# Attention products on tiles of 64 rows and 64 columns, even and odd pairs of heads in two neighbouring banks

## The chip, the cores and the metric

One core of one Trainium2 chip. The metric is the device time of one execution in microseconds; the time of before is the median of three executions. The engines are TensorE (PE, its weight loads shown apart as PEld), VectorE (DVE), ScalarE (ACT), GpSimd (POOL) and SyncE (SP), which here only issues DMAs.

## The reference, cut to what matters

```
# 4 batches, 8 heads, 768 tokens, 48 channels a head
f = 1 / (1 + exp(-f_logit))
for t in range(768):
    state = f[t][:, None] * state + outer(k[t], v[t])      # 48 x 48 for every head
    y[t] = q[t] @ state
x = y, heads side by side: (3072, 384)
x = relu(x @ w_in)**2 @ w_out                              # first layer, 384 -> 2048 -> 384
h = x @ w2_in;  out = (h * tanh(softplus(h))) @ w2_out     # second layer, the same sizes
```

## The kernel before, in words

**The two layers.** Tokens are worked in 6 chunks of 512 columns (128 tokens of each batch), the 2048 inner channels in 16 tiles of 128. For each chunk and tile (96 steps for each layer) `products_up` (L1104) does 9 products of 128x128 weights with 512 columns and `products_down` (L1121) 9 more; every value is split into a high and a low part, hence three products for one. In the first layer ScalarE and VectorE square and split the result (`squares` L574 to L579, `g1_lo` L860). A loop counter k runs over the steps; in iteration k TensorE does `up1(k)` and `down1(k - 2)`, nine products each, then what attention needs. Layer one is k = 0 to 95, layer two starts at k = 96.

**Attention.** It is cut into 24 jobs, j = 4 * chunk + batch, of 128 tokens. The 8 heads are 4 pairs n, the even head on partitions 0 to 47 and the odd one on 64 to 111. A job j >= 4 has four kinds of product, all of plain fp32 numbers, for which the trace shows two matmul records and two weight loads for each product written:
- from the state (L1072): the state before the block times the queries, 12 products of 112x32 weights and 128 columns;
- from the values (L1076): masked scores times values, 16 of 128x32 weights and 128 columns, added to the first in the same bank;
- increments (L1094): keys times values, what the block adds to the state, 16 of 128x32 or 128x16 weights and 48 columns;
- scores (L1046) of the next job: 16 of 48x64 weights, 8 with 128 columns and 8 with 64. They stand on four tiles of the array: rows from 0 or 64, columns from 0 or 64 (`tile_position`). The other three stand on four tiles of all 128 rows and 32 columns.

**The order.** It is written out by hand. `begin[j]` gives the iteration in which the scores of job j are made: 3, 6, 9, 11, 14, 18, 22 and so on, every fourth iteration from 14. `job(k, after, ahead)` says which job a step belongs to. In iteration k = begin[j + 1] TensorE ends with one stretch of attention: `values(j)`, `increments(j)`, `scores(j + 1)`. In iteration k + 1 ScalarE copies the result out as the high part of the first layer's input (`x1_hi`, L558), VectorE brings the state up to date (`state`, L830 and L837), makes the low part (`x1_lo`, L849), masks the scores (`mask`, L787 and L789), and then does `g1_lo(k + 1)`. For jobs 4 to 7 TensorE also transposes the keys one iteration ahead (`keys`, L1024); for jobs 8 to 19 VectorE does it (`keys_turned`, L797). Jobs 20 to 23 have no increments. GpSimd multiplies keys (L490, L491) and L495.

**Banks.** PSUM has 8 banks of 512 columns. `ps_h(t)`, the result of `up1(t)`, alternates between banks 0 and 1; scores use 2 and 3, the result of attention 4, `products_down` 5, 6 and 7; the increments of job j go to the bank in which `up1(k)` of their iteration has been, so they wait until ScalarE has copied it out (`r1_ready`).

**Waits that touch this.** `values` waits for `s_ready` (the state of job j - 4) and `a_out` (mask of j). `up1(k)` two iterations after a stretch waits for `s_ready` of that stretch's job (its bank), and the first `up1` of a chunk for `xs_split` of all its jobs. The last job of a chunk has its stretch two iterations before that `up1`.

## Time and profile before

| | us |
|---|---|
| median of three runs (877.71 to 878.88) | 877.78 |
| the profiled execution, its own time | 877.24 |
| its span, first to last instruction | 875.5 |
| TensorE busy | 866.9 (99%) |
| VectorE, ScalarE, GpSimd busy | 661.9, 586.3, 63.1 |
| granted clock of TensorE, mean | 1.000, the upper of its two levels, 2.4 GHz |

The span runs from the first to the last instruction; the profiled execution's own time has 1.74 us around it. A busy TensorE is not one at its peak, as records overlap. A record's duration runs from its start to its result; what one costs in a stream is the distance to the next start.

### The profile page before, as it was taken

The page shows a single profiled execution, that of the slowest core. Times are in us where ns is not written, and L with a number is a line of the kernel's source. Part 1 is how long each engine was busy: PE and PEld are TensorE (multiplying, and loading weights), DVE is VectorE, ACT ScalarE, POOL GpSimd, SP SyncE. Part 2 cuts the span into 40 slices and gives each one's busy share as a digit, 9 for nine tenths or more (in the row PEclk, how much of TensorE's full clock was granted, in tenths as well). Part 3 has the DMA queues.
Part 4 walks back from the last instruction along what each step waited for, and adds up shares of the span by engine and source line. Part 5 has one row for each costly group of instructions (what it writes and reads, how often), then busy time and mean ns, then how long its engine had stood idle before and what let it go on. Part 6 is the DMA issues. An engine that isn't in the chain of part 4 may idle for free.

```text
span 875.5 us, 16300 instructions
## 1 busy us (share of the span) xinstructions
PE 866.9 (99%) x6218; PEld 718.7 (82%) x6218; DVE 661.9 (76%) x1246; ACT 586.3 (67%) x1010; POOL 63.1 (7%) x72
## 2 busy tenths in 40 slices
PE   8999999999999999999999999999999999999998
PEld 7788888888888888888888888888888888888886
DVE  6978777777777775431343899998898898898886
ACT  5876554555455555444576887887877877877874
POOL 1222111111111111100000000000000000000000
PEclk9999999999999999999999999999999999999999
DMA  9644221122112112100333201101101101100001
GB/s 265 203 156 130 65 82 45 45 95 69 51 45 81 45 45 81 36 1 2 109 97 102 73 19 36 37 1 37 37 0 37 37 1 36 37 1 1 37 1 37
DMA packets 25090, 50.62 MB, mean 58 GB/s; under 512 B 2674, under 2 KB 3442, under 8 KB 25010
## 3 DMA queue, kind: packets, MB, share of 16 engines
q1 hardware_dynamic: 25010, 49.56, 18.0%
q8 instruction: 50, 0.82, 0.4%
q14 instruction: 30, 0.25, 0.1%
HBM read 40.11 MB, written 9.44 MB: 57 GB/s over the span
## 4 chain that ended last, share of the span: by engine, by line
PE 99%; ACT 1%; issue 0%; POOL 0%; ACTq 0%; POOLq 0%
PE ps L1104 45%; PE ps L1121 45%; PE ps L1076 3%; PE ps L1046 2%; PE ps L1072 2%; PE ps L1094 1%; PE ps L1199 0%; PE ps L1030 0%; PE ps L1024 0%; ACT work L518 0%; PE ps L1021 0%; ACT work L522 0%; ACT work L512 0%; ACT work L553 0%; ACT work L597 0%
## 5 line engine op out<-in xcount | busy, mean ns | idle before, releaser
L1104 PE MATMUL ps<-xs,w_hi 128*128 128x512 f32 x1152 | 357.9, 392 | 0.0
L1104 PEld LDWEIGHTS ps<-xs,w_hi 128*128 128x128 f32 x1152 | 214.2, 188 | 44.9 <-issue 0.2
L1104 PE MATMUL ps<-xs,w_lo 128*128 128x512 f32 x576 | 224.1, 389 | 0.0
L1121 PE MATMUL ps<-g_hi,w_hi 128*128 128x512 f32 x576 | 224.1, 389 | 0.0
L1121 PE MATMUL ps<-g_lo,w_hi 128*128 128x512 f32 x576 | 224.1, 389 | 0.0
L1121 PE MATMUL ps<-g_hi,w_lo 128*128 128x512 f32 x576 | 224.1, 389 | 0.0
L860 DVE TENSOR_TENSOR g_lo<-gb,g_hi 128x512 fp32r<-128x512 f32 x96 | 74.8, 779 | 139.9 <-ACT gb L579 139.5
L574 ACT ACTIVATE rb<-ps 128x512 f32<-128x512 f32 x96 | 57.3, 597 | 169.0 <-PE ps L1104 169.0
L1104 PEld LDWEIGHTS ps<-xs,w_lo 128*128 128x128 f32 x576 | 108.1, 188 | 22.7
L1121 PEld LDWEIGHTS ps<-g_hi,w_hi 128*128 128x128 f32 x576 | 108.1, 188 | 22.5
L1121 PEld LDWEIGHTS ps<-g_lo,w_hi 128*128 128x128 f32 x576 | 108.1, 188 | 22.4
L1121 PEld LDWEIGHTS ps<-g_hi,w_lo 128*128 128x128 f32 x576 | 108.1, 188 | 22.4
L605 ACT ACTIVATE work<-ps 128x512 f32<-128x512 f32 x96 | 56.7, 591 | 41.8 <-PE ps L1104 40.5
L623 ACT ACTIVATE g_hi<-work 128x512 fp32r<-128x512 f32 x96 | 60.3, 629 | 28.8 <-DVE work L888 28.3
L616 ACT ACTIVATE work<-work,quarter 128x512 f32<-128x512 f32 x96 | 69.6, 725 | 3.1
L892 DVE TENSOR_TENSOR g_lo<-work,g_hi 128x512 fp32r<-128x512 f32 x96 | 65.7, 684 | 7.5 <-ACT g_hi L623 7.4
L881 DVE SCALAR_TENSOR_TENSOR work<-work 128x512 f32<-128x512 f32 x96 | 66.5, 693 | 3.3
L888 DVE TENSOR_TENSOR work<-work,ps 128x512 f32<-128x512 f32 x96 | 65.9, 687 | 3.3
L871 DVE SCALAR_TENSOR_TENSOR work<-work 128x512 f32<-128x512 f32 x96 | 65.7, 685 | 0.0
L878 DVE SCALAR_TENSOR_TENSOR work<-work 128x512 f32<-128x512 f32 x96 | 65.7, 684 | 0.0
L618 ACT ACTIVATE work<-work 128x512 f32<-128x512 f32 x96 | 60.8, 633 | 3.0
L577 ACT ACTIVATE g_hi<-rb 128x512 fp32r<-128x512 f32 x96 | 60.7, 632 | 3.1
(84 smaller groups left out, 782.9 us busy)
## 6 DMA issues: line engine op xcount, KB each, us to landing
work<-fkq SPq DMA_DIRECT2D x68, 224.0 KB, 3.6
stage<-w SPq DMA_DIRECT2D x24, 384.0 KB, 3.1
work<-v_tok SPq DMA_DIRECT2D x22, 256.0 KB, 3.9
x_scratch<-yo SPq DMA_DIRECT2D x6, 768.0 KB, 4.2
xs<-x_scratch SPq DMA_DIRECT2D x6, 768.0 KB, 4.5
out<-work SPq DMA_DIRECT2D x17, 256.0 KB, 2.1
yo<-w SPq DMA_DIRECT2D x8, 384.0 KB, 4.7
work<-f_tok SPq DMA_DIRECT2D x4, 224.0 KB, 3.2
```

The source lines that it names most:

```text
L577: nc.scalar.activation(g_hi[:, t % 4, :], rb[:, :], ACT.Square).then_inc(s_["g1_hi"], 1)
L616: nc.scalar.activation(rb2[:, i, :], sb2[:, i, :], ACT.Ln, bias=quarter[:, 0:1]).then_inc(s_["l2_ready"], 1)
L618: nc.scalar.activation(rb2[:, i, :], rb2[:, i, :], ACT.Exp, scale=-1.0).then_inc(s_["p2_ready"], 1)
L623: nc.scalar.activation(g_hi[:, t % 4, :], gb2[:, t % 2, :], ACT.Copy).then_inc(s_["g2_hi"], 1)
L860: nc.vector.tensor_tensor(g_lo[:, t % 4, :], gb[:, t % 2, :], g_hi[:, t % 4, :].bitcast(F32), ALU.subtract).then_inc(s_["g1_ready"], 1)
L871: nc.vector.scalar_tensor_tensor(out=sb2[:, i, :], in0=sb2[:, i, :], scalar=QUARTER, in1=rb2[:, i, :], op0=ALU.add, op1=ALU.mult).then_inc ...
L878: nc.vector.scalar_tensor_tensor(out=r, in0=sb2[:, i, :], scalar=-2.0, in1=r, op0=ALU.add, op1=ALU.mult).then_inc(s_["r2_ready"], 1)
L881: nc.vector.scalar_tensor_tensor(out=r, in0=r, scalar=SCALE, in1=zb[:, t % 4, :], op0=ALU.mult, op1=ALU.mult).then_inc(s_["ratio2_ready"], 1)
L888: nc.vector.tensor_tensor(gb2[:, i, :], rb2[:, i, :], ps_h2(t), ALU.mult).then_inc(s_["g2_raw"], 1)
L892: nc.vector.tensor_tensor(g_lo[:, t % 4, :], gb2[:, t % 2, :], g_hi[:, t % 4, :].bitcast(F32), ALU.subtract).then_inc(s_["g2_ready"], 1)
L1104: ins = nc.tensor.matmul(bank, w[:, f, k * P:(k + 1) * P], xs[:, half, part, k, :], start=k == 0 and i == 0, stop=k == KT - 1 and i == 2)
L1121: ins = nc.tensor.matmul(ps[:, 5 + d, :], w[:, f, cols], g[:, slot, :], start=f == 0 and i == 0, stop=f == NF - 1 and i == 2)
```

## The change

Every attention product of jobs 4 to 23 now stands on the same four tiles of 64 rows and 64 columns as the scores. The state is kept with 64 columns a pair of heads instead of 96, the values come in a new layout with 144 columns a pair (the DMA for a job is 288 KB instead of 256). Products whose 128 rows (tokens) went through in one are cut in two halves of 64 rows; the second half of the values' product only covers the 64 later queries. Products of even pairs write to one bank and those of odd pairs to the one beside it: banks 3 and 4 or 4 and 5. `ps_h` alternates between 3 and 5, `products_down` has 6, 7 and 2, scores 0 and 1. A stretch of TensorE (`stretch`) is: from_state turn 0, increments half 0, values half 0, first half of the next scores, from_state turn 1, increments half 1, values half 1, second half of the scores. The two row tiles change banks between the turns; `first_halves_done` stands between. ScalarE copies the result out in five pieces (`x1_rows`) and rounds it (`x1_hi`), VectorE adds what lies in the second part of each bank (`x1_lefts`), adds the increments in three pieces (`state_added`), makes the low part from SBUF and decays the state in one piece. `mask` goes ahead of these on VectorE. Cut to its core (jobs 0 to 3 keep the old form of product, `first_values` and `first_increments`, in other banks):

```diff
-    DS = 2 * D
+    L = D - Q
+    DS = 2 * Q
+    DP = 2 * DS + L
...
+    UP = [3, 5]
+    DOWN = [6, 7, 2]
     PAR = [(0, D), (GAP, R)]
-    ROWS = [(0, GAP), (GAP, R)]
...
-            return 5 if j in (1, 3) else 2
+            return 6 if j in (1, 3) else 0
         def k_bank(j):
-            return j % 2 if j < B else 4
+            return UP[j % 2] if j < B else 4
         def y_bank(j):
-            return (4, 7, 2, 5)[j] if j < B else 4
+            return (4, 2, 0, 6)[j]
...
-        def kv_bank(j):
-            return (3, 3, 6, 6)[j] if j < B else begin[j + 1] % 2
...
+            return ps[:, (1, 1, 7, 7)[j], at:at + NP * D].rearrange("p (n c) -> p n c", c=D)
+        def lower_bank(j):
+            return min(4, UP[begin[j + 1] % 2])
+        def half_bank(j, odd):
+            return lower_bank(j) + odd
+        def ps_head(j, n, e):
+            at = DS * (n // 2)
+            return ps[at:at + DS, half_bank(j, n % 2), C * e:C * e + C]
+        def ps_added(j, n, e):
+            at = 2 * C + D * (n // 2)
+            return ps[GAP * e:GAP * e + D, half_bank(j, n % 2), at:at + D]
+        def ps_both(j, at, size):
+            low = lower_bank(j)
+            return ps[:, low:low + 2, at:at + size]
+        def main_place(n, e):
+            return (2, 2 * (n // 2) + 1 - n % 2) if e else (n % 2, 2 * (n // 2) + 1)
+        def left_place(n):
+            return n % 2, 2 * (n // 2)
...
-            return ps[:, t % 2, :]
+            return ps[:, UP[t % 2], :]
         def ps_h2(t):
-            return ps[:, t % 5, :]
+            return ps[:, (3, 5, 0, 1, 4)[t % 5], :]
...
+        def key_cols(j, n, e):
+            at = (D - D * e if turned(j) else GAP * e)
+            return ktT[:, j % 2, n, at:at + D]
         def turned(j):
             return TURNED <= j < NJ - B
         def v_rows(j):
-            return gb[:, j - 2, :].rearrange("p (h c) -> p h c", c=DV) if j in (2, 3) else vb[:, j % 2, :, :]
+            v = gb[:, j - 2, :] if j in (2, 3) else vb[:, j, 0:H * DV]
+            return v.rearrange("p (h c) -> p h c", c=DV)
+        def v_block(j, n, e):
+            at = DP * n + (DS + L) * e
+            return vb[:, j % 2, at:at + DS]
+        def v_moved(j, n, e):
+            at = DP * n + (Q if e == 0 else DS + 2 * L)
+            return vb[:, j % 2, at:at + D]
...
+            def x1_rows(j):
+                act.wait_ge(s_["y_done"], j + 1)
+                wait(act, s_["xs_split"], j if j > B else 0)
+                nc.scalar.activation(raw[:, 0:2, :], ps_both(j, 0, C), ACT.Copy, scale=-1.0)
+                for n in range(NP):
+                    d, q = main_place(n, 1)
+                    ins = nc.scalar.activation(raw[Q * q:Q * q + Q, d, :], ps_head(j, n, 1)[Q:DS, :], ACT.Copy, scale=-1.0)
+                ins.then_inc(s_["raw_rows"], 1)
             def x1_hi(j):
-                act.wait_ge(s_["y_done"], j + 1)
                 wait(act, s_["h1_done"], NF * (j // B - 1))
-                nc.scalar.activation(xs[:, j // B % 2, 0, :, tokens(j)], ps_y(j), ACT.Copy, scale=-1.0).then_inc(s_["xs_hi"], 1)
+                x = xs[:, j // B % 2, 0, :, tokens(j)]
+                if j < B:
+                    act.wait_ge(s_["y_done"], j + 1)
+                    nc.scalar.activation(x, ps_y(j), ACT.Copy, scale=-1.0).then_inc(s_["xs_hi"], 1)
+                else:
+                    act.wait_ge(s_["raw_ready"], j - B + 1)
+                    nc.scalar.activation(x, raw[:, :, :], ACT.Copy).then_inc(s_["xs_hi"], 1)
...
+            for q in range(4):
+                nc.vector.memset(lefts[Q * q:Q * q + Q, :], float(q % 2 - 1)).then_inc(s_["set_up"], 1)
+            dve.wait_ge(s_["set_up"], 6)
...
+            STATE = [(PAR[0], (Q, DS), (0, Q)), (PAR[0], (0, L), (Q, D)), (PAR[1], (L, DS), (0, D))]
+            def state_added(j):
+                dve.wait_ge(s_["kv_done"], j + 1)
+                dve.wait_ge(s_["raw_ready"], j - B + 1)
+                now = st[:, j % B, :, :].rearrange("p (i o) c -> p o i c", o=2)
+                add = ps_both(j, 2 * C, 2 * D).rearrange("p o (i c) -> p o i c", c=D)
+                for (lo, hi), (to, end), (a, b) in STATE:
+                    new = now[lo:hi, :, :, to:end]
+                    ins = nc.vector.tensor_tensor(new, new, add[lo:hi, :, :, a:b], ALU.add)
+                ins.then_inc(s_["s_added"], 1)
             def state(j):
-                if j >= NJ - B:
-                    return
-                dve.wait_ge(s_["kv_done"], j // 2 * 2 + 2 if j < B else j + 1)
-                if j == 0:
-                    dve.wait_ge(s_["st_zeroed"], 3)
-                new = [st[lo:hi, j % B, :, D * par:D * par + D] for par, (lo, hi) in enumerate(ROWS)]
-                add = [ps_kv(j)[lo:hi, :, :] for lo, hi in ROWS]
-                if j >= B:
-                    for par in range(2):
-                        ins = nc.vector.tensor_tensor(new[par], new[par], add[par], ALU.add)
-                    ins.then_inc(s_["s_added"], 1)
+                dve.wait_ge(s_["pc_ready"], j + 1)
+                if j < B:
+                    dve.wait_ge(s_["kv_done"], j // 2 * 2 + 2)
+                    if j == 0:
+                        dve.wait_ge(s_["st_zeroed"], 3)
+                    for (lo, hi), (to, end), (a, b) in STATE:
+                        decayed = pc[lo:hi, j % 4, :].unsqueeze(2).to_broadcast([hi - lo, NP, b - a])
+                        ins = nc.vector.scalar_tensor_tensor(out=st[lo:hi, j % B, :, to:end], in0=ps_kv(j)[lo:hi, :, a:b], scalar=-1.0,
+                                                             in1=decayed, op0=ALU.mult, op1=ALU.mult)
+                    ins.then_inc(s_["s_ready"], 1)
+                else:
                     dve.wait_ge(s_["s_added"], j - B + 1)
-                    add = new
-                dve.wait_ge(s_["pc_ready"], j + 1)
-                for par, (lo, hi) in enumerate(ROWS):
-                    end = pc[lo:hi, j % 4, :].unsqueeze(2).to_broadcast([hi - lo, NP, D])
-                    ins = nc.vector.scalar_tensor_tensor(out=new[par], in0=add[par], scalar=-1.0, in1=end, op0=ALU.mult,
-                                                         op1=ALU.mult)
-                ins.then_inc(s_["s_ready"], 1)
+                    now = st[0:R, j % B, :, :]
+                    end = pc[0:R, j % 4, :].unsqueeze(2).to_broadcast([R, NP, DS])
+                    nc.vector.scalar_tensor_tensor(out=now, in0=now, scalar=-1.0, in1=end, op0=ALU.mult,
+                                                   op1=ALU.mult).then_inc(s_["s_ready"], 1)
...
+            def x1_lefts(j):
+                dve.wait_ge(s_["raw_rows"], j - B + 1)
+                x = raw[:, 0:2, :]
+                nc.vector.scalar_tensor_tensor(out=x, in0=ps_both(j, C, C), scalar=lefts[:, 0:1], in1=x,
+                                               op0=ALU.mult, op1=ALU.add).then_inc(s_["raw_ready"], 1)
             def x1_lo(j):
                 dve.wait_ge(s_["xs_hi"], j + 1)
                 x = xs[:, j // B % 2, :, :, tokens(j)]
+                if j >= B:
+                    nc.vector.tensor_tensor(x[:, 1, :, :], raw[:, :, :], x[:, 0, :, :].bitcast(F32),
+                                            ALU.subtract).then_inc(s_["xs_split"], 1)
+                    return
...
-                if (j := job(k, 1, -1)) is not None:
-                    state(j)
-                    x1_lo(j)
                 if (j := job(k, 1, 0)) is not None:
                     mask(j)
+                if (j := job(k, 1, -1)) is not None:
+                    x1_lefts(j)
+                    if j < NJ - B:
+                        state_added(j)
+                    x1_lo(j)
+                    if j < NJ - B:
+                        state(j)
...
-                    pe.wait_ge(s_["xs_split"], j - 1 if j > B + 1 else 1)
+                    pe.wait_ge(s_["xs_split"], 1)
+                    if j > B + 1:
+                        pe.wait_ge(s_["s_added"], j - B - 1)
...
-            FROM_STATE = [(h // 4, h % 4, h // 2, 2 * Q * (h % 2)) for h in range(H)]
-            FROM_STATE += [(2, n, n, Q) for n in range(NP)]
...
+            def from_state(j, turn):
+                for i in range(2):
+                    for e, (lo, hi) in enumerate(PAR):
+                        n = 2 * i + (e + turn) % 2
+                        nc.tensor.matmul(ps_head(j, n, e), st[lo:hi, j % B, n, :], qb[lo:hi, j % 3, n, :], start=turn == 0,
+                                         stop=False, skip_group_check=True, tile_position=(lo, DS * i))
+            def increments(j, half):
+                for i in range(2):
+                    for e in range(2):
+                        for lo in (0, HC):
+                            n = 2 * i + (lo // HC + half) % 2
+                            ins = nc.tensor.matmul(ps_added(j, n, e), key_cols(j, n, e)[lo:lo + HC, :], v_moved(j, n, e)[lo:lo + HC, :],
+                                                   start=False, stop=half == 1, skip_group_check=True, tile_position=(lo, GAP * e))
+                return ins
+            def values(j, half):
+                for e in range(2):
+                    for i in range(2):
+                        for lo in (0, HC):
+                            n = 2 * i + (lo // HC + half) % 2
+                            ins = nc.tensor.matmul(ps_head(j, n, e)[:, HC * half:C], v_block(j, n, e)[lo:lo + HC, :],
+                                                   am[lo:lo + HC, j % 2, e, n, HC * half:C], start=False, stop=half == 1,
+                                                   skip_group_check=True, tile_position=(lo, DS * i))
+                return ins
+            def stretch(j):
+                pe.wait_ge(v_in[j % 2], 16 * (j // 2))
+                if j < TURNED - 1:
+                    pe.wait_ge(s_["kT_out"], j + 2)
+                wait(pe, s_["raw_ready"], j - B)
+                wait(pe, s_["s_added"], min(j, NJ - B) - B)
+                if j == B:
+                    pe.wait_ge(s_["xs_split"], 1)
+                pe.wait_ge(s_["s_ready"], j - B + 1)
+                pe.wait_ge(s_["r1_ready"], begin[j + 1] + 1)
+                from_state(j, 0)
+                if turned(j):
+                    pe.wait_ge(s_["kT_turned"], j - TURNED + 1)
+                if j < NJ - B:
+                    increments(j, 0)
+                pe.wait_ge(s_["a_out"], j + 1)
+                values(j, 0).then_inc(s_["first_halves_done"], 1)
+                if j + 1 < NJ:
+                    scores_ready(j + 1)
+                    scores_half(j + 1, 0)
+                pe.wait_ge(s_["first_halves_done"], j - B + 1)
+                from_state(j, 1)
+                if j < NJ - B:
+                    increments(j, 1).then_inc(s_["kv_done"], 1)
+                values(j, 1).then_inc(s_["y_done"], 1)
+                if j + 1 < NJ:
+                    scores_half(j + 1, 1).then_inc(s_["a_done"], 1)
...
-                    pe.wait_ge(s_["s_ready"], min(j + 1, NJ - B))
+                    pe.wait_ge(s_["s_added"], min(j + 1, NJ - B) - B)
+                    pe.wait_ge(s_["raw_ready"], j - B + 1)
...
+                if job(k, 0, 0) == B:
+                    scores(B)
                 if (j := job(k, 0, -1)) is not None:
-                    values(j)
-                    increments(j)
-                if (j := job(k, 0, 0)) is not None:
-                    scores(j)
...
+    def blocks(a):
+        a = a.transpose(0, 2, 1, 3).reshape(b, s, h // 2, 2, d)
+        out = np.zeros((b, s, h // 2, 144), np.float32)
+        out[..., 0:16] = out[..., 64:80] = a[..., 0, 32:48]
+        out[..., 32:64] = a[..., 0, 0:32]
+        out[..., 96:112] = a[..., 1, 32:48]
+        out[..., 112:144] = a[..., 1, 0:32]
+        out = out.reshape(b, s // P, 2, P // 2, h // 2, 144)
+        out[..., 1::2, :] = out[:, :, ::-1, :, 1::2, :]
+        return out.reshape(b, s, h // 2 * 144)
```

## Rows read from the trace of the kernel before

**Rows 1.** The page: busy time by engine, the granted clock, the chain that ended last.

```profile
PE 866.9 (99%) x6218; PEld 718.7 (82%) x6218; DVE 661.9 (76%) x1246; ACT 586.3 (67%) x1010; POOL 63.1 (7%) x72
...
PEclk9999999999999999999999999999999999999999
...
PE 99%; ACT 1%; issue 0%; POOL 0%; ACTq 0%; POOLq 0%
```

**Rows 2.** All waits of TensorE's matmuls: us in total, times, longest.

```profile
PE ps L1199 <- POOL ident L476: 2.5, 1, 2.5
PE ps L1094 <- ACT work L553: 1.4, 1, 1.4
PE ps L1076 <- issue: 1.3, 2, 0.7
```

**Rows 3.** TensorE in order of time around one stretch: start, us, line, form, records.

```profile
192.52 0.39 PE L1121 MATMUL ps<-g_lo,w_hi 128*128 128x512 f32 x1
192.74 0.39 PE L1121 MATMUL ps<-g_hi,w_lo 128*128 128x512 f32 x1
193.06 0.86 PE L1072 MATMUL ps<-work 112*32 112x128 f32 x24
193.74 1.06 PE L1076 MATMUL ps<-work 128*32 128x128 f32 x32
194.62 0.53 PE L1094 MATMUL ps<-work 128*32 128x48 f32 x32
195.07 0.90 PE L1046 MATMUL ps<-work 48*64 48x128 f32 x32
...
195.56 0.41 PE L1046 MATMUL ps<-work 48*64 48x64 f32 x16
195.90 0.73 PE L1104 MATMUL ps<-xs,w_hi 128*128 128x512 f32 x2
```

**Rows 4.** The same for job 22, which has no increments.

```profile
386.18 0.86 PE L1072 MATMUL ps<-work 112*32 112x128 f32 x24
386.86 1.06 PE L1076 MATMUL ps<-work 128*32 128x128 f32 x32
387.85 0.90 PE L1046 MATMUL ps<-work 48*64 48x128 f32 x32
388.68 0.73 PE L1104 MATMUL ps<-xs,w_hi 128*128 128x512 f32 x2
```

**Rows 5.** The same for job 23, which has neither increments nor scores behind it.

```profile
405.22 0.86 PE L1072 MATMUL ps<-work 112*32 112x128 f32 x24
405.90 1.06 PE L1076 MATMUL ps<-work 128*32 128x128 f32 x32
406.89 0.73 PE L1104 MATMUL ps<-xs,w_hi 128*128 128x512 f32 x2
```

**Rows 6.** VectorE in order of time before and behind the stretch of rows 3.

```profile
190.94 0.16 DVE L816 SCALAR_TENSOR_TENSOR pc<-work 112x4 f32<-112x4 f32 x1
...
195.41 0.69 DVE L830 TENSOR_TENSOR work<-work,ps 64x192 f32<-64x192 f32 x2
196.14 1.25 DVE L837 SCALAR_TENSOR_TENSOR work<-work,pc 64x192 f32<-64x192 f32 x2
197.41 0.56 DVE L849 SCALAR_TENSOR_TENSOR xs<-ps,xs 128x384 fp32r<-128x384 f32 x1
197.89 0.85 DVE L787 TENSOR_TENSOR work<-ps,causal 64x256 f32<-64x256 f32 x2
198.75 0.69 DVE L789 TENSOR_TENSOR work<-ps,causal 128x512 f32<-128x512 f32 x1
```

**Rows 7.** ScalarE in order of time around the same stretch.

```profile
191.13 0.60 ACT L574 ACTIVATE rb<-ps 128x512 f32<-128x512 f32 x1 [0.84 <-PE ps L1104]
...
194.87 0.49 ACT L558 ACTIVATE xs<-ps 128x384 fp32r<-128x384 f32 x1 [0.77 <-PE ps L1076]
198.27 0.60 ACT L574 ACTIVATE rb<-ps 128x512 f32<-128x512 f32 x1 [2.91 <-PE ps L1104]
```

**Rows 8.** TensorE in order of time: the second up1 after that stretch.

```profile
200.11 0.62 PE L1104 MATMUL ps<-xs,w_hi 128*128 128x512 f32 x2
```

**Rows 9.** Groups of single lines: TensorE's values, small ScalarE pieces, VectorE's decay (ns min/median/max).

```profile
L1076 PE MATMUL ps<-work 128*32 128x128 f32 x704 | 23.7, 273 | 0.6 <-issue 0.6
...
L660 ACT ACTIVATE causal<-causal x1: 236/236/236, 2.6 to 2.6; 64x64 f32<-64x64 f32 x1
...
L545 ACT ACTIVATE ends<-work x20: 190/193/195, 34.6 to 379.0; 112x4 f32<-112x4 f32 x20
...
L837 DVE SCALAR_TENSOR_TENSOR work<-work,pc x32: 349/431/802, 56.8 to 332.2; 64x192 f32<-64x192 f32 x16, 48x192 f32<-48x192 f32 x16
```

**Rows 10.** Four iterations with one stretch: busy time of each engine, clock, DMA.

```profile
215.35:234.73 19.38, 19.38 (x193) 16.13 (x193) 14.74 (x36) 9.90 (x18) 2.84 (x4) 1.00 0.17 51
```

More of the change, by code:

```diff
@@ L195, in attention_ffn @@
             exped inv_f scanned logged p_ready ends_kept kt_ready gp_ready qp_ready qt_ready pc_ready
[L196 removed]
+            kT_done kT_out kT_over kT_turned a_done a_out y_done kv_done first_halves_done raw_rows raw_ready s_added s_ready
             mx_kept mx_out mx_in mx_reduced flag_ready
@@ L1074, in values @@
                 pe.wait_ge(s_["a_out"], j + 1)
+                opened = set()
                 for d, i, h, at in RESULT:
                     ins = nc.tensor.matmul(y[Q * i:Q * i + Q, d, :], v[:, h, at:at + Q], am[:, j % 2, h % 2, h // 2, :],
-                                           start=s == 0 and d == 0, stop=True, skip_group_check=True, tile_position=(0, Q * i))
+                                           start=i not in opened, stop=True, skip_group_check=True, tile_position=(0, Q * i))
+                    opened.add(i)
@@ L1293 @@
     heads = np.arange(h * d).reshape(h, d)
-    rows = np.concatenate([heads[:, 0:32].ravel(), heads[:, 32:].ravel()])
+    rows = np.zeros((3, 4, 32), np.int64)
+    for n in range(h // 2):
+        at = 2 * (n // 2)
+        rows[n % 2, at] = heads[2 * n:2 * n + 2, 32:].ravel()
+        rows[n % 2, at + 1] = heads[2 * n, 0:32]
+        rows[2, at + 1 - n % 2] = heads[2 * n + 1, 0:32]
+    rows = rows.ravel()
     arrays = {
```

118 lines of the change are left out of this document (56 added, 62 removed).

## The prediction

> **What bounds the kernel now.** I read the page first: TensorE is busy 99% of the span at the upper clock level and the chain that ended last is TensorE's for 99% [rows 1]. Then its waits: four in all, 5.2 us, all before the first layer runs [rows 2]. So behind the first 27 us TensorE never waits, and the time is the sum of what it issues. A busy record doesn't tell what it costs, since records overlap; so I then read TensorE in order of time around one stretch of attention and took distances from start to start [rows 3 to 5]. Last come VectorE and ScalarE beside the stretch, to see what would become late if it shrinks and its copies grow [rows 6 to 9]. Only TensorE's order gives or takes time, unless another engine comes late enough to stop it.
>
> **What a product costs on small tiles.** The records of these products run four abreast, one on each tile. 32 records of L1076 take 193.74 to 194.62, 0.88 us, so a group of four with 128 columns costs 0.109 us [rows 3]. The scores, already on tiles of 64x64, have 16 records with 128 columns, from 195.07 to 195.56, and 16 with 64 columns, from 195.56 to the layer's product at 195.90 [rows 3]. That product comes 0.11 late: its first two records take 0.73, where two of these have 0.62 elsewhere [rows 3, 8], and entering it costs about the same; taking 0.11 off 0.34 leaves 0.23, or 0.058 for a group of four with 64 columns. Of the 0.49 for the first four groups, 4 x 0.109 = 0.44 are columns and 0.05 a slow first group. A change from tiles of 32 columns to tiles of 64x64 costs a gap as well: with no increments between, L1076 takes 0.99 to the scores (386.86 to 387.85) instead of 0.88 [rows 3, 4], so 0.11, and with the slow first group 0.16. The increments, 194.62 to 195.07, are then 0.45 - 0.11 = 0.34, 0.043 for each of their 8 groups.
>
> **The change, part by part, for a job with increments** (L1094 ends with job 19, so 16 of them):
> - From the state: 12 products become 8, each with 64 columns of weights, rows of one pair of heads' half. 6 groups become 4, all with 128 columns: 0.68 becomes 4 x 0.109 = 0.44.
> - Values: 16 products as before, but 8 have 128 columns and 8 have 64, because the early queries skip the late keys. 0.88 becomes 4 x 0.109 + 4 x 0.058 = 0.67.
> - Increments: 16 as before, 48 columns, but with 48 columns of weights instead of 32. The trace has no such group. Below it stands the present one, 0.043; above it the 64-column group of the scores, 0.058. The line through 0.109 at 128 columns and 0.058 at 64 gives 0.045 at 48; I take that, as both operands have 48 columns: 8 x 0.045 = 0.36 for 0.34. The ends give 0.34 and 0.46.
> - Scores: the same 32 records, 0.67.
> - The change of tile shape inside the stretch goes, 0.11; the slow first group stays, now at the stretch's head, where a smaller one stood (0.68 for six groups of 0.109 leaves 0.02). Entering from and leaving to the layers' products stay.
> Before: 193.06 to 195.90 less the exit's 0.11 is 2.73 us. After: 0.05 + 0.44 + 0.36 + 0.67 + 0.67 = 2.19. Saved: 0.54 us; 0.55 without rounding, and I go on with 0.55. Sixteen of them give 8.8 us.
>
> Jobs 20 to 22 have no increments: 386.18 to 388.68 less 0.11 is 2.39 [rows 4], after 0.05 + 0.44 + 0.67 + 0.67 = 1.83, so 0.56 each, 1.7 in all. Job 23 has no scores behind it: 1.67 - 0.11 = 1.56 [rows 5], after 1.16: 0.40. **The sum is 8.8 + 1.7 + 0.4 = 10.9 us.**
>
> The rows on increments (0.34 us for 32 records) show starts about 0.011 us apart on the mean [rows 3]. The Trainium skill, "TensorE: Matmul & The Clock Gate" (Back-to-back issue gap, and Part 1), says that matmuls never start closer than about 25 ns, however few columns they have. By that rule 112 records can't take less than 2.80 us and the change would bring almost nothing; it is the second rival below, and the trace does not agree with it on these four tiles.
>
> **Beside other work, what must still fit.** I count from t0, the layer's first product behind a stretch (195.90 in rows 3).
> - Head of the stretch: all products now write a bank of `ps_h`, so TensorE waits for ScalarE's copy of up1(k) before anything, not only before the increments. That copy ended at 191.73 [rows 7], the stretch began at 193.06 [rows 3]: 1.3 us to spare. Behind this wait stand the whole stretch and both layers.
> - The next job's scores begin about 1.1 us earlier. Their last input ahead, VectorE's queries (L816), were done at 191.1 [rows 6], 2.8 us before.
> - Inside, `first_halves_done` makes TensorE wait for its own values half 0. A 128-column product's result comes 0.27 us after its start [rows 9], and the group that waits stands five groups behind, of which the first is its own, 0.55 us; its weights are loaded one group ahead, at 0.44. So the cover is 0.17 less the signal's way, some 0.1 us. Were the wait to cost as much again as that, 0.13, it would cost it in each of 20 stretches.
> - Behind: up1(k + 2) overwrites the bank, so it waits for `raw_ready` and `s_added`. It stands at 200.11, t0 + 4.21 [rows 8]. Mask first: VectorE takes 0.85 + 0.69, overlapped 1.5, from about t0 + 0.1 to t0 + 1.6 [rows 6]. ScalarE meanwhile copies five pieces; one of 64 columns took 0.24, one of 4 columns 0.19, one of 3 x 128 columns 0.49, one of 512 0.60 [rows 7, 9], so about 0.4 + 4 x 0.28 = 1.5 at most, done before the mask. `x1_lefts`, 256 columns, from 0.56 for 384: 0.42, t0 + 2.0. Three additions of 128, 64 and 192 columns, against 0.35 for 192 (L830): 0.8, t0 + 2.8. That leaves 1.4 us.
> - `x1_hi` (0.49) runs beside the additions, `x1_lo` ends near t0 + 3.3. At a chunk's first product `xs_split` is needed at t0 + 4.21 too: 0.9 us to spare, in 5 places. The state's decay, `g1_lo(k + 1)` and, for jobs 8 to 19, the turning of keys follow as now; `g1_lo` is needed two iterations on.
> - SP: the same number of DMAs; the values' one grows by an eighth and is issued a window ahead. POOL's queue is passed by nothing. Jobs 0 to 3 keep their products; four tiny memsets come, the state's shrinks by a third; VectorE's decay of jobs 0 to 3 has three pieces for two. I cost the start at 0, within 0.5 either way.
>
> **Rivals.**
> 1. *The gain is partly lost* (chance 0.13). Increments at 0.058 a group cost 16 x 8 x 0.013 = 1.7 us; a wait at the turn of 0.13 costs 2.6 in 20 stretches. Both: 877.78 - 10.9 + 4.3 = 871.2; one of them about 869. For it: no group with 48 columns of weights is in the trace, and the cover at the turn is thin. Against it: the line through two measured groups.
> 2. *A floor on starts* (0.03). 112 records at 25 ns are 2.80, beside 2.73 now: 877 to 878, no change. The mechanism would be one queue that hands out products at a fixed pace. For it: 24 records in 0.68 are 28 ns each; against it: 32 in 0.34 are 11 [rows 3].
> 3. *Evacuation becomes the bound, slower* (0.05). ScalarE's five copies lie ahead of everything on VectorE but the mask. If each costs a full 0.60 like the 512-column one [rows 7], they end at t0 + 2.9; and if VectorE's pieces stretch as L837 did, from 0.35 to 0.80 us, while GpSimd multiplies keys beside it [rows 9], 1.2 becomes 2.6. Then up1(k + 2) starts at t0 + 5.5, 1.3 late, against 0.55 saved: 20 x 0.75 = 15 us, 893. It decides from t0 + 4.76 on. Against it: 1.4 us to spare, and both prices must be more than doubled at once.
> 4. *The products don't run four abreast* (0.02). With 64 rows instead of 48, or with even and odd pairs in neighbouring banks, pairs might queue; at two abreast 2.1 us a stretch would come on top, far slower. Against: the scores do it now, with banks apart for the two row tiles, as here.
>
> **How the numbers follow.** The forecast, with 0.77, is the sum: the profiled execution took 877.24 (span 875.5 and 1.74 around it) and would take 866.3; the median of the runs is 877.78, 0.54 above, so **866.9**. Below, the increments at 0.043 and a start 0.5 faster and some rounding give 865.8. Above, the first rival's single costs reach 869 and both 871.2; the range 865.8 to 870.0 holds the forecast's cases and the greater part of the first rival. What this kernel's measurement can tell from no change is about 0.2%, 1.8 us. Faster by more: 0.77 + 0.13 + 0.01 for a third rival that comes late but before t0 + 4.76, 0.91. Within: 0.03. Slower: the other 0.04 of the third and the fourth's 0.02, 0.06.
>
> **What the profile after would show.** TensorE still at 99%, waits of 5 us in the start only. A stretch's records: 16 from the state, 32 increments, 32 values, 32 scores, no gap between kinds, 2.3 us from the first to the layer's product; four groups of increments in 0.18; four iterations with one stretch 18.83 us instead of 19.38 [rows 10]. Wrong if a wait of L1104 on VectorE or ScalarE shows (rival 3), a gap before the second from_state (rival 1), or starts within a stretch that never come closer than 25 ns (rival 2).

## The result and the profile after

The changed kernel takes 869.2 us in the median of four runs (868.44 to 869.84), the kernel before, run beside it, 877.79. The ratio is 0.9896, 95% interval 0.9884 to 0.9908: 8.6 us faster by the medians, where 10.9 were forecast. The profiled execution took 868.44 us with a span of 866.7, against 877.24 and 875.5.

TensorE is as full as before; the page's lines that answer to [rows 1]:

```profile
PE 858.8 (99%) x6058; PEld 712.2 (82%) x6058; DVE 655.7 (76%) x1274; ACT 616.1 (71%) x1110; POOL 62.4 (7%) x72
...
PEclk9999999999999999999999999999999999999999
```

160 records of matmuls are gone, 8 in each of 20 stretches. All waits of TensorE's matmuls, as in [rows 2] (us in total, times, longest):

```profile
PE ps L1342 <- POOL ident L527: 2.5, 1, 2.5
PE ps L1179 <- ACT work L604: 1.4, 1, 1.4
PE ps L1125 <- ACT work L563: 0.6, 1, 0.6
```

They still lie all ahead of the layer's first product; no wait on VectorE or ScalarE has come in behind it. One stretch in order of time, which answers to [rows 3] (L1188 from the state, L1197 increments, L1207 values, L1143 scores, L1265 and L1247 the layer):

```profile
189.54 0.39 PE L1265 MATMUL ps<-g_hi,w_lo 128*128 128x512 f32 x1
189.86 0.45 PE L1188 MATMUL ps<-work 48*64 48x128 f32 x8
190.13 0.36 PE L1197 MATMUL ps<-work 64*48 64x48 f32 x16
190.31 0.63 PE L1207 MATMUL ps<-work 64*64 64x128 f32 x16
190.76 0.62 PE L1143 MATMUL ps<-work 48*64 48x128 f32 x16
191.20 0.40 PE L1188 MATMUL ps<-work 48*64 48x128 f32 x8
191.42 0.36 PE L1197 MATMUL ps<-work 64*48 64x48 f32 x16
191.59 0.43 PE L1207 MATMUL ps<-work 64*64 64x64 f32 x16
191.84 0.41 PE L1143 MATMUL ps<-work 48*64 48x64 f32 x16
192.19 0.50 PE L1247 MATMUL ps<-xs,w_hi 128*128 128x512 f32 x1
```

Read start to start: 189.86 to 192.19 is 2.33 us, where [rows 3] had 2.84 (193.06 to 195.90). Nothing stands between the kinds: the second turn (191.20) comes 0.44 behind the scores' first half, its four groups, so the wait at the turn is covered. The increments take 0.18 for four groups, 0.045 each, as put. Four iterations with one stretch, which answer to [rows 10]:

```profile
208.67:227.56 18.89, 18.89 (x185) 15.70 (x184) 14.08 (x36) 11.39 (x24) 2.74 (x3) 1.00 0.18 53
```

18.89 instead of 19.38, where 18.83 was forecast. And job 23, the last, which answers to [rows 5]:

```profile
396.46 0.45 PE L1188 MATMUL ps<-work 48*64 48x128 f32 x8
396.73 0.62 PE L1207 MATMUL ps<-work 64*64 64x128 f32 x16
397.44 0.45 PE L1188 MATMUL ps<-work 48*64 48x128 f32 x8
397.71 0.41 PE L1207 MATMUL ps<-work 64*64 64x64 f32 x16
398.05 0.50 PE L1247 MATMUL ps<-xs,w_hi 128*128 128x512 f32 x1
```

Here is a hole: the values start at 396.73 and the second turn at 397.44, 0.71 us later, for four groups that take 0.44. Job 23 has no next scores, so nothing covers `first_halves_done`. 1.59 us instead of 1.67: 0.08 saved where 0.40 was forecast.

VectorE and ScalarE behind the stretch (t0 is now 192.19), which answer to [rows 6, 7]:

```profile
192.41 0.86 DVE L856 TENSOR_TENSOR work<-ps,causal 64x256 f32<-64x256 f32 x2
193.28 0.69 DVE L858 TENSOR_TENSOR work<-ps,causal 128x512 f32<-128x512 f32 x1
193.88 0.47 DVE L928 SCALAR_TENSOR_TENSOR work<-ps,lefts,work 128x256 f32<-128x256 f32 x1
194.46 0.78 DVE L898 TENSOR_TENSOR work<-work,ps 48x128 f32<-48x128 f32 x3
195.28 0.56 DVE L935 TENSOR_TENSOR xs<-work,xs 128x384 fp32r<-128x384 f32 x1
```

```profile
192.09 0.38 ACT L610 ACTIVATE work<-ps 128x256 f32<-128x256 f32 x1 [1.20 <-PE ps L1207]
192.48 1.11 ACT L613 ACTIVATE work<-ps 32x128 f32<-32x128 f32 x4
194.45 0.53 ACT L624 ACTIVATE xs<-work 128x384 fp32r<-128x384 f32 x1 [0.86 <-DVE work L928]
```

ScalarE's five pieces end at 193.59, t0 + 1.40, ahead of the mask's end. The increments are added at t0 + 3.05 (forecast 2.8), the low part is made at t0 + 3.65 (forecast 3.3). The bank is needed at t0 + 4.2.

Where the 8.8 us of the spans went, in starts of TensorE: 16 stretches with increments are 0.51 us shorter (8.2), three without 0.55 (1.7), the last 0.08: 9.9. The layer's first product came at 27.46 instead of 26.94, which gives 0.5 back, and 0.6 more is lost in hundredths: 0.3 in the nine products behind the 16 stretches with increments, 0.02 each (nothing behind the four without), 0.1 in those behind the three transposes of keys (L1119), and the rest in places that I didn't find. 9.9 - 0.5 - 0.6 = 8.8.

### The profile page after: what moved, and what is told of

Its sections match the earlier page's. It is cut to its first block, busy times and chain, and to the rows that moved or that the text cites. A ratio compares the mean times of both kernels' runs of the same rounds, so it can differ in the third digit from the quotient of the medians.

```text
span 866.7 us, 16168 instructions
## 1 busy us (share of the span) xinstructions
PE 858.8 (99%) x6058; PEld 712.2 (82%) x6058; DVE 655.7 (76%) x1274; ACT 616.1 (71%) x1110; POOL 62.4 (7%) x72
## 4 chain that ended last, share of the span: by engine, by line
PE 98%; DMA 1%; SPq 0%; ACT 0%; issue 0%; DVE 0%; ACTq 0%
PE ps L1247 46%; PE ps L1265 45%; PE ps L1143 2%; PE ps L1207 2%; PE ps L1188 1%; DMA work<-fkq 1%; PE ps L1167 1%; PE ps L1197 1%; PE ps L1119 0%; PE ps L1179 0%; SPq L341 0%; PE ps L1116 0%; PE ps L1125 0%; SPq L354 0%; ACT work L563 0%
## 5 line engine op out<-in xcount | busy, mean ns | idle before, releaser
L1247 PE MATMUL ps<-xs,w_hi 128*128 128x512 f32 x1152 | 357.9, 392 | 0.0
L1247 PEld LDWEIGHTS ps<-xs,w_hi 128*128 128x128 f32 x1152 | 214.3, 188 | 44.9
L1247 PE MATMUL ps<-xs,w_lo 128*128 128x512 f32 x576 | 224.5, 390 | 0.0
L1265 PE MATMUL ps<-g_hi,w_hi 128*128 128x512 f32 x576 | 224.2, 389 | 0.0
L1265 PE MATMUL ps<-g_lo,w_hi 128*128 128x512 f32 x576 | 224.1, 389 | 0.0
L1265 PE MATMUL ps<-g_hi,w_lo 128*128 128x512 f32 x576 | 224.1, 389 | 0.0
L949 DVE TENSOR_TENSOR g_lo<-gb,g_hi 128x512 fp32r<-128x512 f32 x96 | 68.9, 718 | 130.1 <-ACT gb L645 129.6
L1247 PEld LDWEIGHTS ps<-xs,w_lo 128*128 128x128 f32 x576 | 108.1, 188 | 22.8
L1265 PEld LDWEIGHTS ps<-g_lo,w_hi 128*128 128x128 f32 x576 | 108.1, 188 | 22.6
L1265 PEld LDWEIGHTS ps<-g_hi,w_lo 128*128 128x128 f32 x576 | 108.1, 188 | 22.5
L1265 PEld LDWEIGHTS ps<-g_hi,w_hi 128*128 128x128 f32 x576 | 108.1, 188 | 22.4
```

The source lines that it names most:

```text
L949: nc.vector.tensor_tensor(g_lo[:, t % 4, :], gb[:, t % 2, :], g_hi[:, t % 4, :].bitcast(F32), ALU.subtract).then_inc(s_["g1_ready"], 1)
L1247: ins = nc.tensor.matmul(bank, w[:, f, k * P:(k + 1) * P], xs[:, half, part, k, :], start=k == 0 and i == 0, stop=k == KT - 1 and i == 2)
L1265: ins = nc.tensor.matmul(ps[:, DOWN[d], :], w[:, f, cols], g[:, slot, :], start=f == 0 and i == 0, stop=f == NF - 1 and i == 2)
```

## The experiments

Theory: TensorE's order of products is the time, by group costs, tile shape changes and the cover at the turn; the other engines have slack. Rivals: a floor on starts, evacuation as the bound, and, for what is missing, chance at the start.

**The changed kernel again** (`e0_after`, and `e10_after_again` in a later group of runs). The kernel is the changed one as it stands.

> The changed kernel again, on the chip and in the rounds of the runs beside it. Theory (TensorE's order is the time): its span is that of the first trace, 866.7 us, within the spread of its four timed runs (868.44 to 869.84), and nearly all of the spread lies ahead of the layer's first product, 27.46 us in the first trace, where DMAs are still waited for. Each stretch is again 2.42 us from product to product beyond one product's 0.227, where the kernel before had 2.93. Rival (the stretches themselves vary from run to run): stretches differ from 2.42 by more than 0.02.

Measured: 870.0 us in the median of 5 (ratio to the kernel before 0.9905, 0.9892 to 0.9917). Stretches 2.42 again in all 16. The first product came at 30.73 us, not 27.46, and behind it one small gap between layers' products was 0.46 wider. Most of the late start is the clock. The last column but two is the granted clock of a stretch of 2 us, and 0.50 is the lower level, 1.2 GHz:

```profile
10.00:12.00 2.00, 1.10 (x26) 0.67 (x18) 1.74 (x5) 0.95 (x3) 0.00 (x0) 1.00 1.08 236
12.00:14.00 2.00, 1.59 (x8) 1.38 (x8) 1.40 (x4) 0.88 (x3) 0.00 (x0) 0.70 1.08 237
14.00:16.00 2.00, 2.00 (x35) 1.66 (x34) 1.49 (x4) 1.08 (x2) 0.00 (x0) 0.50 1.06 255
16.00:18.00 2.00, 2.00 (x25) 1.56 (x28) 1.86 (x5) 0.54 (x1) 0.00 (x0) 0.50 1.05 372
18.00:20.00 2.00, 2.00 (x26) 1.44 (x18) 0.72 (x3) 0.16 (x1) 0.00 (x0) 0.59 1.06 305
```

```profile
12.41 1.70 PE L1125 MATMUL ps<-rb,work 128*112 128x128 f32 x8 [1.31 <-ACT work L563]
```

TensorE was busy 1.10 of the 2 us before 12.00, waited for ScalarE until 12.41, and then worked nearly 7 us at the lower level. From there to the scores that stand ahead of job 1's values pass 8.19 us (12.41 to 20.60), where the first trace, at the upper level, has 5.11 (12.22 to 17.33): 3.1 of the 3.3 us. In `e9` the same wait took 1.42 us and the clock stayed at 1.00, so why it fell is open. The spread is at the start, as the theory has it.

> The changed kernel once more, beside the two other orders of the same products: about 869.5; behind the layer's first product 839.2 us again, all spread ahead of it.

869.83 us (0.9899, 0.9884 to 0.9913); first product at 28.50, and 839.2 us from there to the span's end of 867.7, as in the first trace (866.7 - 27.46). The kernel before has 875.5 - 26.94 = 848.6. Behind the start the change is worth 9.3 to 9.4 us, and steadily so.

**The values' second half over all columns** (`e2_all_columns`).

```diff
-  matmul(ps_head(j, n, e)[:, HC * half:C], v_block(j, n, e)[lo:lo + HC, :], am[lo:lo + HC, j % 2, e, n, HC * half:C], ...)
+  matmul(ps_head(j, n, e)[:, 0:C], v_block(j, n, e)[lo:lo + HC, :], am[lo:lo + HC, j % 2, e, n, 0:C], ...)
```

> The second half of the values' product covers all 128 queries again instead of the 64 later ones (the weights of the early ones are zero there). One part of the change undone. Theory (a group of four costs its columns, 0.109 us at 128 and 0.058 at 64): 4 groups x 0.051 = 0.20 us in each of 20 stretches, 4.1 us more than the changed kernel, about 873. Rival (loads of 64 columns of weights or a fixed pace of starts bound these groups, so columns cost nothing): no more than 0.5 us more.

873.54 us (0.9948, 0.9933 to 0.9962), 3.5 more than the changed kernel beside it; each stretch 0.205 longer, which is 20 x 0.205 = 4.1. In its trace the second values take 0.46 to the scores:

```profile
194.06 0.63 PE L1207 MATMUL ps<-work 64*64 64x128 f32 x16
194.52 0.41 PE L1143 MATMUL ps<-work 48*64 48x64 f32 x16
```

instead of 0.25 (191.59 to 191.84). A group costs its columns. The total rose by 3.5 and not by 4.1; 0.2 of the difference is that the nine products behind a stretch take 2.18 us here and 2.19 in the changed kernel. The cut of the columns is about as large a part of a stretch's gain as the fewer products from the state, which took 0.68 us and now take 0.27 + 0.22 (189.86 to 190.13, 191.20 to 191.42). That second part was read off the trace and not undone by itself.

**Two changes of tile shape** (`e3_before_two_changes`), an edit of the kernel before.

```diff
                 if (j := job(k, 0, -1)) is not None:
                     values(j)
-                    increments(j)
                 if (j := job(k, 0, 0)) is not None:
                     scores(j)
+                if (j := job(k, 0, -1)) is not None:
+                    increments(j)
```

> The kernel before, with the next job's scores put between values and increments. The products are the same, but in 16 stretches the tiles now change twice, from 32 columns to 64x64 and back, instead of once; in the other 4 nothing changes. Theory (a change of tile shape costs 0.11 us of gap and about 0.05 of a slow first group): 16 x 0.16 = 2.6 us more than the kernel before, about 880.4. This prices what the change takes out of a stretch. Rival (the gap of 0.11 is the wait for the scores' inputs and not the change of shape): within 0.5 us of the kernel before.

880.92 us against 878.48 (ratio 1.0026, 1.0014 to 1.0037): 2.4 more. A stretch:

```profile
195.95 0.86 PE L1072 MATMUL ps<-work 112*32 112x128 f32 x24
196.63 1.06 PE L1076 MATMUL ps<-work 128*32 128x128 f32 x32
197.62 0.90 PE L1046 MATMUL ps<-work 48*64 48x128 f32 x32
198.45 0.54 PE L1094 MATMUL ps<-work 128*32 128x48 f32 x32
198.92 0.50 PE L1104 MATMUL ps<-xs,w_hi 128*128 128x512 f32 x1
```

2.97 us from the first to the layer's product instead of 2.84 [rows 3]. The scores now take 0.83 to the increments without the layer behind them, so both changes, into 64x64 and back, cost their gap. The price inside the stretch is 0.13 a change here, between the bare gap of 0.11 and the 0.16 put, and the nine products behind the stretch take 0.03 more (2.20 instead of 2.17): 16 x 0.16 = 2.6, as put. The Trainium skill, "TensorEngine Tiling (Array Packing)" (Key Properties), says that a change of tiling mode drains the array and a change of tile within a mode doesn't; this trace agrees so far that each change of mode has its gap, 0.13 us for one more, and the four kinds on tiles of 64x64 in the changed kernel's stretch follow each other without one.

**The turn without cover** (`e4_turn_uncovered`).

```diff
-                if j + 1 < NJ:
-                    scores_ready(j + 1)
-                    scores_half(j + 1, 0)
                 pe.wait_ge(s_["first_halves_done"], j - B + 1)
...
                 if j + 1 < NJ:
+                    scores_ready(j + 1)
+                    scores_half(j + 1, 0)
                     scores_half(j + 1, 1).then_inc(s_["a_done"], 1)
```

> The first half of the next scores no longer stands between the two turns but at the stretch's end, so TensorE waits for its own values half 0 with nothing in between, as it does in job 23 of the changed kernel, where the next product came 0.38 us behind the last instead of 0.11 and had a slow first group, 0.05. Theory (the scores cover that wait, and the cover is worth 0.27 + 0.05): 19 stretches x 0.32 = 6.1 us more than the changed kernel, about 875, and each stretch 2.74 us instead of 2.42. Rival (job 23's gap has another cause, such as the copy or mask of the last job): stretches stay at 2.42 and the time within 0.5 us.

875.65 us (0.9965, 0.9954 to 0.9977), 5.6 more than the changed kernel; stretches 2.74 instead of 2.42, 0.32 each, as put. That is 6.1 us in 19 stretches; the nine products behind a stretch give 0.3 back, as they take 2.17 us here and not 2.19. The hole stands where the last job of the changed kernel has it:

```profile
194.84 0.63 PE L1207 MATMUL ps<-work 64*64 64x128 f32 x16
195.56 0.45 PE L1188 MATMUL ps<-work 48*64 48x128 f32 x8
```

0.72 for four groups again. So the hole costs 0.27 and the slow first group behind it 0.05, whichever job it is. The last record of the values ends at 195.47 (194.84 + 0.63), 0.09 before the next start, which fits a wait for that result. Without the scores in between two thirds of the change's gain would be gone. The products of the two turns go to the same two banks from the other row tile; a version that leaves this wait out wasn't tried, as the order would then not be given. So that the hole is this wait, and not the change of row tiles on a bank, is argued from these times and not shown.

**More copies on ScalarE** (`e5_copies_small` with two more, `e6_copies_large` with five more).

```diff
+                for again in range(2):      # 5 in the other
+                    nc.scalar.activation(raw[:, 0:2, :], ps_both(j, 0, C), ACT.Copy, scale=-1.0).then_inc(s_["copied"], 1)
+                    act.wait_ge(s_["copied"], 2 * (j - B) + again + 1)
                 nc.scalar.activation(raw[:, 0:2, :], ps_both(j, 0, C), ACT.Copy, scale=-1.0)
```

> The changed kernel with ScalarE's first copy of the result made three times instead of once, one after the other, about 0.9 us more in each of 20 stretches, ahead of VectorE's work on the result. In the changed kernel's trace the copies end at t0 + 1.40, VectorE takes them up at t0 + 1.69 behind the mask, has the increments added at t0 + 3.05 and the low part at t0 + 3.65; TensorE needs the first at t0 + 4.21, and the second there too at five chunk ends. Theory (evacuation has 1.1 us to spare): VectorE starts 0.6 later, TensorE still waits nowhere but perhaps a few hundredths at chunk ends: within 0.6 us of the changed kernel. Rival (evacuation already bounds the stretch and ate the part of the gain that is missing): 0.6 us a stretch, 12 us more.

870.89 us (0.9911, 0.9891 to 0.9930), beside 869.6 for `e7` and 870.0 for the changed kernel in another group: about 1 more, where at most 0.6 was put. No stretch grew. The low part was late at four chunk ends, and each cost 0.3 us; with smaller delays at three other places the trace has 1.7 more behind the first product:

```profile
102.78 0.56 DVE L938 TENSOR_TENSOR xs<-work,xs 128x384 fp32r<-128x384 f32 x1
```

```profile
103.11 0.39 PE L1268 MATMUL ps<-g_hi,w_lo 128*128 128x512 f32 x1
103.55 0.70 PE L1250 MATMUL ps<-xs,w_hi 128*128 128x512 f32 x2
```

It ended at 103.34, when the product was due; the product came at 103.55, 0.22 behind its place, and its first two records took 0.70, 0.08 more than the usual 0.62. From a result of VectorE to a product of TensorE that waits for it pass 0.2 us, which I had left out of the slack. In this trace the place of the product is 103.11 + 0.23 = 103.34.

> The same with the first copy made six times, about 2.15 us more. Theory: VectorE's work ends 1.9 us later, so the bank is free at about t0 + 4.9, 0.7 past the need, in the 11 or 12 stretches that aren't the last of a chunk, 1.3 past it in the 5 that are, and little where there are no increments: about 15 us more than the changed kernel, 884, slower than the kernel before. That is the slower rival of the prediction made true, and where it decides. Rival (TensorE's waits don't look at this): no change.

890.79 us (1.0141, 1.0123 to 1.0160): slower than the kernel before by 12, and about 21 more than the changed kernel, where 15 was put. Its waits of TensorE:

```profile
PE ps L1250 <- DVE work L901: 9.1, 11, 1.1
PE ps L1250 <- DVE xs L938: 5.2, 4, 1.3
...
PE ps L1268 <- DVE g_lo L952: 1.1, 1, 1.1
PE ps L1122 <- DVE work L901: 0.7, 1, 0.7
```

Eleven stretches wait for the added increments, four chunk ends for the low part, and a chunk end costs VectorE's `g1_lo` as well. An ordinary stretch lost 0.92 us where 0.7 was put; the 0.2 from VectorE to TensorE is of the size of the difference. The rival's mechanism is real: two more copies (put at 0.9 us a stretch) cost about 1 us in all, five more (put at 2.15) cost 21.

**The mask behind the result** (`e7_mask_last`): the two `if` blocks of VectorE's `iteration` in the order of before.

> The changed kernel with VectorE's mask behind its work on the result, as before the change, and not ahead of it: one part of the change undone. Theory (nobody waits for either within the slack): the same time within 0.5 us; VectorE then waits for ScalarE's copies until t0 + 1.4 and has the increments added near t0 + 2.8, as early as now. Rival (the mask's place matters, through a later mask or a later first-layer split g1_lo): over 1 us more.

869.61 us (0.9897, 0.9878 to 0.9915). No difference that these runs can tell; where the mask stands neither costs nor saves.

**Values ahead of increments in the first half** (`e9_values_first`).

```diff
                 from_state(j, 0)
+                pe.wait_ge(s_["a_out"], j + 1)
+                last = values(j, 0)
                 if turned(j):
                     pe.wait_ge(s_["kT_turned"], j - TURNED + 1)
                 if j < NJ - B:
-                    increments(j, 0)
-                pe.wait_ge(s_["a_out"], j + 1)
-                values(j, 0).then_inc(s_["first_halves_done"], 1)
+                    last = increments(j, 0)
+                last.then_inc(s_["first_halves_done"], 1)
```

> The changed kernel with values half 0 ahead of increments half 0 in each stretch. In the changed kernel the first group behind the increments is late both times: 0.125 instead of 0.109 at 128 columns, 0.072 instead of 0.058 at 64. Theory (weights of 64 columns can't be loaded within a group of 0.045 us): the late group is now the first of the scores behind the increments, the values' own first group takes 0.109 to 0.113, and the stretch stays at 2.42. Rival (the values' products are late for a reason of their own, such as 64 rows or the banks): the values' first group stays at 0.125 and the scores' at 0.109 to 0.113.

One execution: 870.03 us, stretches 2.42. The extra hundredths moved as the theory has them:

```profile
191.77 0.62 PE L1207 MATMUL ps<-work 64*64 64x128 f32 x16
192.21 0.36 PE L1197 MATMUL ps<-work 64*48 64x48 f32 x16
192.39 0.63 PE L1143 MATMUL ps<-work 48*64 48x128 f32 x16
192.84 0.40 PE L1188 MATMUL ps<-work 48*64 48x128 f32 x8
```

The values now take 0.44 and the scores behind the increments 0.45; start by start, in the half with 128 columns the group behind the increments takes 0.125 and the values' own first group 0.113. The lateness goes with the place behind groups of 0.045, not with the values.

**The order of the first jobs' values.** `e1_first_order` and `e11_first_order_again` change the list `RESULT` so that neighbours stand on different tiles; `e8_one_tile_first` sorts it by tile.

```diff
+            RESULT.sort(key=lambda p: p[1])      # e8; in e1 and e11 dealt out tile by tile, one from each in turn
```

> Only the order of the 16 products of values of jobs 0 to 3 changes, so that neighbours stand on different tiles. In the changed kernel they come as column tiles 1,1,3,3,1,0,3,2,0,2,0,2,..., and 32 records take 1.47 us where the kernel before took 0.88. The new channel layout puts 5 products on tiles 0 and 2 and 3 on tiles 1 and 3, so 5 x 2 records on the fullest tile. Theory (products on one tile queue, on different tiles they don't): 32 records take 10 x 0.109 = 1.09 us, and the layer's first product comes up to 0.5 us earlier than in the unchanged order, depending on how much of the 4 x 0.38 us lies beside waits for other engines: total 0.1 to 0.5 us less. Rival (the later start, 27.46 instead of 26.94, comes from a DMA that landed late in that one run): records shorten in the same way, but the first product of the layer stays where it is against the changed kernel run beside it.

> The changed kernel with the values' products of jobs 0 to 3 sorted by column tile, so that neighbours nearly always share one: 32 records should take about 31 x 0.107 = 3.3 us instead of 1.3 from first to last start, 4 x 2 us more on TensorE ahead of the layer. Theory (the order of these products lies on the path to the layer's first product, so what the change itself did to it, 1.27 for 0.81 us in each of 4 jobs, is a step that the prediction wrongly put at nothing): the whole kernel takes 5 to 8 us more than the changed one, 875 to 878; scaled by 0.46 / 2, the change's own share would be 1 to 2 us. Rival (TensorE waits at the start for DMAs and ScalarE and hides it): under 3 us more, share under 0.7.

> The order in which neighbours stand on different tiles, once more (32 records 1.02 us from first to last start instead of 1.27). With the time per us of order taken from the one-tile order: theory 4 x 0.25 = 1 us less on TensorE, so 0.5 to 1 us less than the changed kernel beside it; rival: under 0.3.

| order of 16 products | first to last start, us | median, us | ratio to before |
|---|---|---|---|
| by tile (e8) | 2.19 in jobs 0 and 1, 1.98 in 2 and 3 | 872.66 | 0.9928 (0.9916 to 0.9939) |
| as changed (e0, e10) | 1.27 | 870.0, 869.83 | 0.9905, 0.9899 |
| dealt out (e1, e11) | 1.02 | 869.57, 869.8 | 0.9902, 0.9893 |

The products behave as put, but for the sorted ones, which took about 2.1 and not 3.3. The total follows only partly: 2 x 0.92 + 2 x 0.71 = 3.3 us more on TensorE cost 2.8, and 4 x 0.25 = 1.0 us less brought 0.0 to 0.4, which these runs can't tell from nothing. One reason can be seen. In the trace of before, where these products are quick, TensorE stops twice amid them for nothing that the profile shows:

```profile
17.26 0.62 PE L1076 MATMUL ps<-work 128*32 128x128 f32 x11
18.44 0.85 PE L1076 MATMUL ps<-work 128*32 128x128 f32 x21 [0.56 <-issue]
```

In the changed kernel's first trace, at 1.27 us for each job, these stops are gone; with the dealt order they come back (0.75 and 1.12 us in e1). In all traces together, the values of the four jobs took longer than without stops by 1.9 and 2.4 us in the old order, 2.5 and 2.0 in the dealt one and 0.0 to 1.2 in the eight traces of the changed one at the upper clock; sorted, they show no stop. So what is saved in the products returns, in part or whole, as stops. That is a tendency in few traces; its cause was not tested.

The first pair of traces shows what this comes to. The last group of L1030 (now L1125) ahead of these jobs:

```profile
11.78 1.13 PE L1030 MATMUL ps<-rb,work 128*112 128x128 f32 x8
```

```profile
12.22 1.13 PE L1125 MATMUL ps<-rb,work 128*112 128x128 f32 x8 [0.60 <-ACT work L563]
```

From there to the layer's first product pass 15.16 us before and 15.24 after: slower products and lost stops nearly cancel. 0.44 of the 0.52 us of the later start lies ahead, in a wait for ScalarE, whose L559 and L563 wait in turn for the DMA of `f_tok` (1.3 us in all, 0.6 before) and for VectorE (0.3, nothing before). This group started between 12.22 and 14.21 in the twelve traces of the changed kernel and its variants, and at 11.78 and 12.39 in the two with the old start. Whether the change itself makes it later was not tested.

The first layer product came anywhere from 27.46 to 30.73 in nine traces with the changed order of values, and at 26.94 and 28.44 in two with the old. The dealt order is no better than the changed kernel beyond the interval.

## Why the prediction held, and which terms were off

The time, 869.2, lies inside 865.8 to 870.0, near its upper end, and the sum was 2.3 us too large: 1.0 in the stretches, 0.6 in the products behind them and 0.7 at the start. That the range reaches so far is owed to a rival whose costs never came, so that part is luck. The stretches, 9.9 of the 10.9 us forecast, came by the prediction's mechanism. Point by point:

- *TensorE's order is the time, from start to start.* Held. Every edit of this order moved the time within 0.6 us of what it moved in the stretches (e2, e3, e4), while a mask moved on VectorE did nothing (e7).
- *Costs of groups.* 0.109 at 128 columns, 0.058 at 64, 0.045 at 48 for the unseen shape: all held, and e2 charges the columns at 0.205 a stretch for 0.20.
- *A stretch with increments, 0.55 saved.* It was 0.51. The missing 0.04 is mostly one thing, missed in the sum: the group behind the increments comes 0.015 late, twice (e9 shows that it goes with the place). That its weights can't be loaded in 0.045 us is argued, not shown.
- *Jobs 20 to 22, 0.56.* Measured 0.55.
- *Job 23, 0.40.* This step failed: 0.08. I had worked out the cover of `first_halves_done`, named what hides it, and then took it as there in all 20 stretches, in the one that has no scores too. Its price there, 0.13, was too low as well: e4 shows 0.32 when the cover is wholly gone.
- *The start at 0, "jobs 0 to 3 keep their products".* This failed too. They keep their number and form, but the new channel layout orders them 1, 1, 3, 3 by tile, and 0.81 us became 1.27 in each. The medians leave 9.3 - 8.6 = 0.7 for the start. How much of it is this order isn't settled: e8 charges 0.86 us for each us of such products, which would make 1.6 of 1.8, but it has no stops left to lose; the dealt order gives back less than 0.5, and in the first pair of traces the order's share is 0.1, the wait for ScalarE ahead of it 0.4.
- *Slack of the other engines.* 1.4 was put for the bank, and it was 1.15 by the ends, 0.9 with the way of a signal to a product; for the low part 0.9, in truth 0.35. Enough, and e5 and e6 show where it ends.
- *Rivals.* The floor of 25 ns is refuted for these tiles: 32 records start in 0.36 us. Evacuation as a bound needs a delay as large as that of e6. Of the partly lost gain neither named cost came (increments at 0.058, a stall at each turn), but the loss was of its size.
- Open: the 0.02 us that the nine products behind a stretch with increments lose (2.19 us, 2.17 before). It was there with the mask last too (e7), and hardly or not at all where the stretch is longer (2.18 in e2, 2.17 in e4).

## What to carry to other kernels

Where an engine is full, price products by distances between starts, in groups as wide as the tiles run, and count changes of tile shape (0.13 us here) and waits of the engine for itself (0.27 and 0.05 for a slow group). Whatever covers such a wait must be there in the last round as well: look at the first and the last job one by one. And a change of data layout reorders products that it seems not to touch; print the sequence of tiles.

## What the runs showed of the hardware that was not expected

- fp32 products of 64 rows and 64 columns run four abreast as those of 48 rows do, 0.109 us for four records of 128 columns.
- A group with weights of 64 columns that follows a group of 0.045 us comes 0.015 us late.
- Products whose neighbours share a tile slow down, but not to one after the other: sorted by tile, 32 records took 2.19 us (1.98 in two of the jobs), less than 31 x 0.107.
- At the start TensorE stops for 0.3 to 1.1 us amid products with no wait that the profile shows; the stops were longer in sum where the products ran quicker (1.9 to 2.5 us in all at 0.81 and 1.02 us a job, 0.0 to 1.2 at 1.27, none when sorted). Why was not tested.
- The granted clock fell to its lower level for nearly 7 us in one start (e0), which cost 3.1 us, and stayed at the upper one behind a wait as long in another trace (e9).
- From VectorE's result to the start of the product that waits for it pass 0.2 us (e5).
